# Two half products for each of the first two up-projection blocks, and a different place for the output weights' rounding, in the last layer

### What does this kernel compute?

```python
def _moe2_ref(x, w_in, w_out):          # x 2304x512, w_in 512x2048, w_out 2048x512
    h = x @ w_in
    g = np.maximum(h, 0.0) + np.log1p(np.exp(-np.abs(h)))
    return (g @ w_out).astype(np.float32)
```

### Which lines change?

The first two up-projection blocks of the first group are made by `hidden_half`, each as one product over tiles 0 and 1 and another over tiles 2 and 3; the first halves wait for two tiles instead of four. Tiles 2 and 3 are transposed behind the first half of block 0. TensorE's warm-up has 14 products instead of 12, and two more follow each of the first two transposed tiles. Three pieces of the output weights are split ahead of the tiles instead of four; the other five are split inside the first pair of blocks: on ScalarE behind the pair's exponentials and ahead of its logarithms, on VectorE behind the pair's second subtraction (`s_g1`) and ahead of its last addition (`s_g`).

```diff
--- before.py
+++ after.py
@@ -1302,7 +1302,7 @@
     s_st = sem("s_st2")
 
     PAIRS = KF2 // 2
-    EARLY = 4
+    EARLY = 3
     PIECE = 2 * DM
 
     def groups(eng, group):
@@ -1380,6 +1380,19 @@
                     ins = nc.tensor.transpose(t_ps[c % 2][:, kc * P:(kc + 1) * P], src[:, kc * P:(kc + 1) * P],
                                               ident[:, :])
                 ins.then_inc(s_tt, 1)
+
+            def hidden_half(fc, half_):
+                w = slice(half_ * 2 * P, (half_ + 1) * 2 * P)
+                pe.wait_ge(s_tl, 2 * (half_ + 1))
+                for kc in range(KD):
+                    at = kc % 2 * F2 + fc * P
+                    w_hi, w_lo = (ring[:, 0, 2 * (kc // 2) + x, at:at + P] for x in range(2))
+                    x_hi, x_lo = (xT[:, 0, x, kc, w] for x in range(2))
+                    nc.tensor.matmul(h_ps[fc][:, w], w_hi, x_hi, start=kc == 0, stop=False)
+                    nc.tensor.matmul(h_ps[fc][:, w], w_hi, x_lo, start=False, stop=False)
+                    ins = nc.tensor.matmul(h_ps[fc][:, w], w_lo, x_hi, start=False, stop=kc == KD - 1)
+                if half_:
+                    ins.then_inc(s_h1, 1)
 
             def hidden(b, fc, tiles):
                 n = tiles * P
@@ -1416,14 +1429,22 @@
                     ins = nc.tensor.matmul(o_ps[t][:, :], g_lo, w_hi, start=False, stop=fc == KF2 - 1)
                 ins.then_inc(s_l2, 1)
 
-            warm_up(nc, h_ps[0][:, :], ring[:, 0, 0, :], 12)
-            for c in range(FULL):
+            warm_up(nc, h_ps[0][:, :], ring[:, 0, 0, :], 14)
+            for c in range(2):
                 tile_T(0, c, yg_first[:, c, :])
+                warm_up(nc, h_ps[0][:, :], ring[:, 0, 0, :], 2)
+            hidden_half(0, 0)
+            for c in range(2, FULL):
+                tile_T(0, c, yg_first[:, c, :])
+            hidden_half(1, 0)
+            for fc in range(2):
+                hidden_half(fc, 1)
 
             def group(b, tiles, nxt):
                 for q in range(PAIRS):
-                    hidden(b, 2 * q, tiles)
-                    hidden(b, 2 * q + 1, tiles)
+                    if q or not (isinstance(b, int) and b == 0):
+                        hidden(b, 2 * q, tiles)
+                        hidden(b, 2 * q + 1, tiles)
                     if q:
                         second(b, 2 * q - 2, tiles)
                         c = next_tile(q)
@@ -1461,12 +1482,14 @@
 
             act.preload_act_table_set("natural_log_exp_and_others")
             w_out_hi(0, EARLY)
-            for c in range(FULL):
+            for c in range(2):
                 scale_tile(0, c, yg_first[:, c, :])
-                if c:
-                    tile_hi(0, c - 1)
-            tile_hi(0, FULL - 1)
-            w_out_hi(EARLY, KF2 // 2)
+            for c in range(2):
+                tile_hi(0, c)
+            for c in range(2, FULL):
+                scale_tile(0, c, yg_first[:, c, :])
+            for c in range(2, FULL):
+                tile_hi(0, c)
 
             def group(b, tiles, nxt):
                 n = tiles * P
@@ -1484,6 +1507,8 @@
                         act.wait_ge(s_abs, g + 1)
                         nc.scalar.activation(ea[fc % 2][:, 0:n], ea[fc % 2][:, 0:n], ACT.Exp,
                                              scale=-1.0).then_inc(s_ex, 1)
+                    if first and q == 0:
+                        w_out_hi(EARLY, KF2 // 2)
                     for fc in (2 * q, 2 * q + 1):
                         g = KF2 * b + fc
                         act.wait_ge(s_cr, g + 1)
@@ -1531,7 +1556,6 @@
             w_out_lo(0, EARLY)
             for c in range(FULL):
                 tile_lo(0, c)
-            w_out_lo(EARLY, KF2 // 2)
 
             def group(b, tiles, nxt):
                 n = tiles * P
@@ -1554,6 +1578,8 @@
                         dve.wait_ge(s_cr, g + 1)
                         dve.wait_ge(s_rel, g + 1)
                         nc.vector.tensor_tensor(r_, r_, e_, ALU.subtract).then_inc(s_g1, 1)
+                    if first and q == 0:
+                        w_out_lo(EARLY, KF2 // 2)
                     for fc in (2 * q, 2 * q + 1):
                         g = KF2 * b + fc
                         u_, r_ = (x[fc % 2][:, 0:n] for x in (ub, rc))
```

### Where does the old version spend its time?

One profiled execution on the slowest core, in us unless ns is written; L12 is line 12 of the kernel. 1 busy time (PEld: TensorE's weight loads), 2 busy tenths in 40 slices (PEclk: granted clock), 3 DMA queues, 4 the chain that ended last, 5 costly groups with the idle time before them and its releaser, 6 DMA issues. The chain is left out here.

```text
span 1145.2 us, 18078 instructions
## 1 busy us (share of the span) xinstructions
PE 1079.3 (94%) x5747; PEld 849.1 (74%) x5748; DVE 600.3 (52%) x1222; ACT 555.5 (49%) x997; POOL 521.8 (46%) x496
## 2 busy tenths in 40 slices
PE   4988999989997599999999997899999999999997
PEld 3766777767775488888888886688788788788886
DVE  5866887878883212122121212755655555565564
ACT  4765788778782322222122223645445445454454
POOL 7555687776652164467445753123132223222221
PEclk9998999999998799999999999899999999999999
DMA  3475233253212756866786674000100010010010
GB/s 109 143 220 184 73 116 83 74 167 94 73 58 78 270 208 187 312 233 239 268 326 237 246 251 158 17 19 19 38 10 29 1 46 18 9 37 19 1 38 19
DMA packets 59936, 135.32 MB, mean 118 GB/s; under 512 B 24280, under 2 KB 28120, under 8 KB 57056
## 3 DMA queue, kind: packets, MB, share of 16 engines
q0 software_dynamic: 14496, 84.94, 21.3%
q1 hardware_dynamic: 45376, 49.58, 14.3%
HBM read 76.83 MB, written 19.92 MB: 84 GB/s over the span
## 5 line engine op out<-in xcount | busy, mean ns | idle before, releaser
L1368 POOL TENSOR_TENSOR gl<-rc,gh 128x512 fp32r<-128x512 f32 (+1 forms) x80 | 92.9, 1181 | 300.5 <-ACT gh L1496 300.5
L988 POOL TENSOR_TENSOR ring<-raw,ring 128x1024 f32 (+1 forms) x64 | 151.1, 2390 | 47.6 <-DMA ring<-raw 47.5
L564 DVE TENSOR_REDUCE nmx<-sc_ps 128x1 f32<-128x576 f32 x160 | 120.5, 753 | 61.3 <-PE sc_ps L327 60.3
L451 ACT ACTIVATE ering<-sc_ps,nmx 128x576 f32<-128x576 f32 x160 | 117.8, 736 | 11.9 <-DVE nmx L564 11.8
L1399 PE MATMUL c_h<-c_xT,ring 128*128 128x512 f32 (+2 forms) x320 | 120.6, 377 | 3.1 <-DVE c_xT L1520 3.1
L1546 DVE TENSOR_SCALAR rc<-c_h 128x512 f32<-128x512 f32 (+1 forms) x80 | 51.0, 637 | 137.1 <-ACT ea L1483 135.3
L326 PE MATMUL sc_ps<-khl,qhh 128*128 128x288 f32 x320 | 107.7, 351 | 14.1 <-POOL khl L775 12.2
L1400 PE MATMUL c_h<-c_xT,ring 128*128 128x512 f32 (+2 forms) x320 | 120.8, 377 | 0.0
L462 ACT ACTIVATE pT<-t_ps 128x512 f32<-128x512 f32 (+1 forms) x160 | 90.1, 563 | 62.0 <-PE t_ps L344 59.3
L376 PE MATMUL o_ps<-pT,v 128*64 128x320 f32 (+1 forms) x640 | 109.1, 455 | 11.3 <-DMA v<-in_v_dram 9.8
L1401 PE MATMUL c_h<-c_xT,ring 128*128 128x512 f32 (+2 forms) x320 | 119.5, 373 | 0.0
(11 more groups left out here) (201 smaller groups left out, 2311.6 us busy)
## 6 DMA issues: line engine op xcount, KB each, us to landing
ring<-raw POOLq DMA_DIRECT2D x16, 2048.0 KB, 10.2
raw<-in_moe_w_dram POOLq DMA_DIRECT2D x14, 2048.0 KB, 9.6
q_in<-in_q_dram SPq DMA_DIRECT2D x64, 144.0 KB, 2.8
k_in<-in_k_dram SPq DMA_DIRECT2D x64, 144.0 KB, 2.8
xs<-rows_in SPq DMA_DIRECT2D x25, 256.0 KB, 4.1
slots_out<-ys SPq DMA_DIRECT2D x25, 256.0 KB, 4.4
v<-in_v_dram SPq DMA_DIRECT2D x32, 128.0 KB, 2.6
first<-in_moe_w_dram SPq DMA_DIRECT2D x2, 2048.0 KB, 11.0
```

What stands on the lines that cost most here:

```text
L451: nc.scalar.activation(flat(ering[g % 2]), halves(sc_ps[g % NS]), ACT.Exp, bias=nmx[:, g % 4, 0:1]).then_inc(s_e, 1)
L564: nc.vector.reduce_max(nmx[:, at, 0:1], halves(sc_ps[g % NS]), AX_XY, negate=True).then_inc(s_max, 1)
L988: ins = nc.gpsimd.tensor_tensor(ring[:, bass.ds(side, 1), 2 * u + 1, w].rearrange("p o w -> p (o w)"), raw[u][:, w], ring[:, bass.ds(side, ...
```

### What were the times without the change?

| what | value |
|---|---|
| median of 3 runs | 1147.25 us (1146.99 to 1147.85) |
| the profiled execution: its own time | 1146.91 us |
| the profiled execution: its span | 1145.2 us |
| TensorE busy with matmuls | 1079.3 us, 94% of the span |
| VectorE busy | 600.3 us, 52% |
| ScalarE busy | 555.5 us, 49% |
| GpSimd busy | 521.8 us, 46% |
| mean granted TensorE clock | 0.978 of full speed |

### What was expected?

TensorE's stream from the last layer's first `second` on was taken as the bound, so its start and clock count: 2.1 us later start plus some 2.1 us of slow products, +4.2 us, gave 1151.3 us, range 1148.6 to 1154.0.

### Faster or slower?

About level: a run takes 0.41% more time than it did.

The changed kernel took 1152.2 us (median of 9 runs, 1150.22 to 1157.36) and the kernel before, on the same chip, 1147.85 us (9 runs). The ratio is 1.0041 with a 95% interval of 1.0025 to 1.0057: slower by 0.41%, some 4.7 us. The profiled execution of after took 1150.89 us, with a span of 1149.3 us (1145.2 before).

The account below looks back on a forecast made before the run.

Parts of the forecast that it names:

- The up-projection gains.: Last layer's up-projection: starts at 719.1 us instead of about 722.3, mostly full clock, block 0 ready near 724.3 instead of 727.6.
- The pieces delay the first `second`.: VectorE, between first pair's subtractions and last additions: five pieces take 5.8 us, first `second` at 738.4 us, 2.1 us later.
- The clock falls in the idle stretch.: TensorE before the first `second`: idles some 7 us, then about eleven products at 0.43 instead of 0.24 us add 2.1 us.
- The sum.: Whole kernel: later first `second` (2.1 us) plus slow products (some 2.1 us) make +4.2 us, 1151.3 us.
- The way to the other side: Last layer: halves start by 717 us, clock survives, first `second` unmoved, about 1147 us; within 0.2% had chance 0.15.

### Why was the prediction right?

The main cause of the loss: the five late low pieces of the output weights, 5.76 us of VectorE, stand between the first pair's subtractions and its additions, and the first `second` (the product with the output weights) waits for these additions. With the rounding put back alone the kernel took 1148.57 us, against 1148.7 us for the kernel before; with the rounding moved alone, and the products whole as before, it took 1156.8 us. ScalarE's high pieces were moved and put back together with them; that VectorE's are the ones that count is read from the profile of the changed kernel, where ScalarE's logarithms ended at 733.51 us and the additions began at 736.18 us. By these rows, ScalarE's pieces alone would have let the additions begin near 733 us (an estimate; no run moved one engine's pieces alone), no later than the 733.50 us of the kernel before.

- *The up-projection gains.* The prediction had block 0 ready near 724.3 us instead of 727.6, at full clock. ScalarE took it up at 725.02 us, and the granted clock was 1.00 where it had been 0.50. The entry of the last layer was 0.5 us later in this profile, so the term fits. Whether the extra warm-up or the earlier halves keep the clock up was not separated. Nor does the gain count by itself: with the half products alone the first `second` came 1.0 us earlier, and the times show no difference (ratio 1.0001, 0.999 to 1.0013). In the kernel before, VectorE had used the wait for block 0 to split weights, and with the rounding put back it is still busy with that when block 0 is ready.
- *The pieces delay the first `second`.* Predicted: 5.8 us for the five pieces, the start at 738.4 us, 2.1 us later. Measured: 5.76 us and 738.93 us, which is 2.1 us later once the 0.5 us later entry is taken off. The prediction did not count ScalarE's pieces on this path, and as they ended first, that made no difference. The two parts of the change work against each other in this sum: moving the rounding alone delays the start by 5.8 us, and with the half products as well it is 3.7 us less.
- *The clock falls in the idle stretch.* TensorE idled 6.66 us (predicted: some 7), and the granted clock fell from 1.00 to 0.50, from 2.4 to 1.2 GHz. Here the size was off: about 11 slow products and 2.1 us were predicted, about 7 slow products and 1.4 us measured. In the kernel with the rounding moved alone it was 14 products and 2.7 us, behind an idle stretch of 5.96 us, so this count is not fixed. The Trainium skill, in "TensorE: Matmul & The Clock Gate" (section "What's actually happening"), says that the low clock is the default and that activity releases it, with only two levels; the products of 0.43 and 0.23 us agree.
- *The sum.* Predicted +4.2 us; the profiles give +3.6 us from the start of the warm-up on, and the ratio 1.0041 (1.0025 to 1.0057) makes 4.7 us (2.9 to 6.5). The measured 1152.2 us lies 0.9 us above the predicted 1151.3, which is itself 0.15 us less than 1147.25 and 4.2 make. That the sum came this close is in part luck: its clock term was 0.7 us too large, and some 1 us of the 4.7 us is outside what the profiles show behind the start of the warm-up, which the interval allows. Profiles of different kernels here entered the last layer up to 2.9 us apart (709.70 to 712.63 us) after stages that none of the changes touches, so the last microsecond is not to be explained from single runs.
- *The way to the other side*, a first `second` that starts no later because the halves begin by 717 us and the clock holds, did not come: the first half product began at 719.14 us, behind the second tile's low part, and the clock did not survive the idle stretch.

### What carries over to other kernels?

Before moving work out of one wait, look at which engine ends the next one: here VectorE's weight splitting had used a wait for TensorE, and moving it behind that wait put it between the elementwise work and TensorE's next product. A faster front (block 0 some 2.6 us earlier) is lost where the engine behind it is given more work ahead of its last step. And deferred work is better placed behind the step that the bottleneck waits for than ahead of it: the same five pieces behind the additions instead of ahead of them brought the ratio from 1.0041 back to 1.0005. That made the kernel no faster than it had been before the change, as the work then held up the second pair. And work that two engines share needs the place of both looked at: there VectorE's low pieces waited 1.64 us for ScalarE's first high piece.

### What did the runs show of the hardware?

Some of VectorE's operations were slower beside GpSimd's subtractions, and one was not. With the five pieces behind the additions, the first of them overlapped GpSimd's two subtractions (timelines of that kernel, GpSimd and VectorE):

```profile
733.90 2.52 POOL L1368 TENSOR_TENSOR gl<-rc,gh 128x512 fp32r<-128x512 f32 x2 [14.61 <-ACT gh L1519]
...
735.39 2.11 DVE L1552 TENSOR_TENSOR ring<-raw,ring 128x1024 fp32r<-128x1024 f32 x1 [1.64 <-ACT ring L1480]
737.42 1.21 DVE L1552 TENSOR_TENSOR ring<-raw,ring 128x1024 fp32r<-128x1024 f32 x1
```

The piece that starts at 735.39 us, while GpSimd works until 736.42 us, takes 2.11 us, and the next one, with GpSimd idle, 1.21 us. The difference, 0.90 us, is nearly the 1.03 us of overlap. The Trainium skill, in "SBUF — State Buffer" (section "Who interferes with whom"), says that a VectorE instruction with two inputs in SBUF contends with a GpSimd instruction that reads SBUF, that their shared ports are an exclusive lock, and that the order of issue decides who blocks; the trace agrees in size, for this one piece.

In the changed kernel GpSimd works from 737.62 to 740.12 us (timeline of VectorE):

```profile
738.99 0.69 DVE L1570 TENSOR_SCALAR rc<-c_h 128x512 f32<-128x512 f32 x1 [1.51 <-POOL gl L1368]
739.60 0.81 DVE L1574 TENSOR_SCALAR ub<-ea 128x512 f32<-128x512 f32 x1
...
741.77 0.68 DVE L1570 TENSOR_SCALAR rc<-c_h 128x512 f32<-128x512 f32 x1
742.37 0.42 DVE L1574 TENSOR_SCALAR ub<-ea 128x512 f32<-128x512 f32 x1
```

L1574 takes 0.81 us beside GpSimd and 0.42 us without it; L1570, which reads the up-projection block, takes 0.69 and 0.68 us.

The slow products behind an idle stretch of TensorE numbered 7 in one kernel (6.66 us idle) and 14 in another (5.96 us idle), one profile each, and cost 1.4 and 2.7 us, which a forecast of such a loss has to allow for.
